# Chunk loads reordered, part of a last load left out and a last maximum taken from other data, in a fused attention, mixture and feed-forward kernel

**Profiler page.** The page is one execution under the profiler, slowest core; times in us unless marked ns, Lnnn a source line. Parts: engine busy times, 40 slices in busy tenths (PEclk is TensorE's granted clock), DMA queues, the critical chain, the costliest instruction groups (busy, mean ns, idle before and its releaser), DMA issues.

```text
span 448.9 us, 10507 instructions
## 1 busy us (share of the span) xinstructions
PE 431.5 (96%) x4344; PEld 375.4 (84%) x4344; DVE 245.7 (55%) x432; ACT 215.6 (48%) x429; POOL 245.3 (55%) x316
## 2 busy tenths in 40 slices
PE   6799999999899989999999999999999999999996
PEld 5687887888753345688899999999999999999995
DVE  1244636555263039997474746574747464646463
ACT  1133333333311127687576565656565656565651
POOL 1644434444010019970387777777776868686860
PEclk9899999999999999999999999999999999999999
DMA  8889999999999998001010101010101010101011
GB/s 300 342 319 396 422 356 426 415 413 419 311 408 412 423 414 332 1 0 47 1 49 1 47 1 49 2 47 1 49 1 47 1 49 1 47 1 48 2 48 47
DMA packets 14479, 75.18 MB, mean 167 GB/s; under 512 B 1888, under 2 KB 2016, under 8 KB 7136
## 3 DMA queue, kind: packets, MB, share of 16 engines
q1 hardware_dynamic: 14288, 74.26, 41.6%
q10 hardware_dynamic: 144, 0.25, 0.2%
HBM read 68.21 MB, written 6.29 MB: 166 GB/s over the span
## 4 chain that ended last, share of the span: by engine, by line
PE 84%; DMA 12%; DVE 2%; ACT 1%; issue 0%; SPq 0%; DVEq 0%
PE bank L822 45%; DMA ring<-in_qkv_dram 7%; PE bank L726 5%; PE bank L807 5%; PE bank L748 5%; DMA wraw<-in_w_out_dram 4%; PE bank L468 4%; PE bank L496 4%; PE bank L630 3%; PE bank L521 2%; PE bank L482 2%; PE bank L530 1%; PE bank L511 1%; PE bank L593 1%; PE bank L541 1%; PE bank L536 1%
## 5 line engine op out<-in xcount | busy, mean ns | idle before, releaser
L968 ACT ACTIVATE z<-bank 128x512 f32<-128x512 f32 x95 | 56.8, 598 | 95.7 <-PE bank L726 95.7
L882 ACT ACTIVATE ghi<-z 128x512 fp32r<-128x512 f32 (+2 forms) x177 | 93.4, 573 | 3.1 <-POOL z L440 2.5
L822 PE MATMUL bank<-wtlo,ghi 128*128 128x256 f32 x320 | 90.6, 283 | 0.0
L822 PE MATMUL bank<-wthi,ghi 128*128 128x256 f32 x320 | 90.6, 283 | 0.0
L822 PE MATMUL bank<-wthi,glo 128*128 128x256 f32 x320 | 90.6, 283 | 0.0
L1231 DVE TENSOR_TENSOR glo<-z,ghi 128x384 fp32r<-128x384 f32 x80 | 47.9, 599 | 76.5 <-POOL z L440 76.5
L437 POOL TENSOR_TENSOR z<-z 128x256 f32<-128x256 f32 x80 | 85.5, 1069 | 6.3
L435 POOL TENSOR_TENSOR z<-z 128x128 f32<-128x128 f32 x80 | 41.1, 514 | 61.8 <-ACT z L968 60.8
L1236 DVE TENSOR_TENSOR glo<-z,ghi 128x512 fp32r<-128x512 f32 x80 | 59.4, 743 | 15.6 <-ACT ghi L882 15.5
L822 PE MATMUL bank<-whi,ghi 128*128 128x256 f32 x240 | 67.9, 283 | 0.0
L822 PE MATMUL bank<-wlo,ghi 128*128 128x256 f32 x240 | 67.9, 283 | 0.0
(11 more groups left out here) (145 smaller groups left out, 682.1 us busy)
## 6 DMA issues: line engine op xcount, KB each, us to landing
ring<-in_qkv_dram SPq DMA_DIRECT2D x23, 1024.0 KB, 7.9
w1a<-in_w_dram SPq DMA_DIRECT2D x16, 1024.0 KB, 9.7
w<-in_w_dram SPq DMA_DIRECT2D x14, 1024.0 KB, 10.1
out_dram<-ot SPq DMA_DIRECT2D x24, 256.0 KB, 2.3
win<-in_w_in_dram SPq DMA_DIRECT2D x4, 1024.0 KB, 15.1
wraw<-in_w_out_dram SPq DMA_DIRECT2D x8, 512.0 KB, 16.4
w<-in_w_dram SPq DMA_DIRECT2D x4, 512.0 KB, 10.6
ring<-in_qkv_dram SPq DMA_DIRECT2D x2, 512.0 KB, 6.1
```

What stands on the lines that cost most here:

```text
L822: last = pe.matmul(to, left, right, start=(opens and f == 0 and i == 0), stop=(f == HP - 1 and i == 2), skip_group_check=True)
L882: return nc.scalar.activation(dst, src, ACT.Copy)
L968: nc.scalar.activation(z[n % 4][:, 0:4, :].rearrange("p a t -> p (a t)"), bank[:, 0, :], ACT.Gelu_apprx_sigmoid).then_inc(gated, 1)
```

**Timings so far.**

| | before |
|---|---|
| time, median of 3 runs | 452.18 us (449.52 to 452.28) |
| profiled execution: its own time, its span | 450.89 us, 448.9 us |
| busy PE, DVE, ACT, POOL | 431.5, 245.7, 215.6, 245.3 us |
| chain that ended last | PE 84%, DMA 12%, DVE 2%, ACT 1% |
| HBM read, written | 68.21 MB, 6.29 MB |

**Computes.**

```python
def _attn_ref(q, k, v):                     # (4, 8, 768, 64)
    gamma = 1.0 - 2.0 ** (-5.0 - np.arange(H)); scale = 1.0 / np.sqrt(D)
    for t in range(S):
        state = gamma * state + einsum('bhd,bhe->bhde', k[:, :, t], v[:, :, t])
        y[:, :, t] = scale * einsum('bhd,bhde->bhe', q[:, :, t], state)

def _moe_ref(x, phi, w1, w2):               # x 3072 x 512, 8 experts x 4 slots, w1 8 x 512 x 1024, w2 8 x 1024 x 512
    logits = x @ phi
    d = softmax(logits, axis=0); slot_input = d.T @ x        # over all 3072 tokens
    slot_out[e] = np.maximum(slot_input[e] @ w1[e], 0.0) @ w2[e]
    c = softmax(logits, axis=1); return c @ slot_out

def _moe2_ref(x, w_in, w_out):              # 512 x 2048, 2048 x 512
    h = x @ w_in
    return (h * (1.0 / (1.0 + np.exp(-1.702 * h)))) @ w_out
```

**Patch.**

- Of a batch's last chunk, the natural keys (columns 1024 to 1535 of 2048) are no longer loaded.
- The second chunk's load is cut in two, its queries and keys ahead of the table `qtab`, its natural keys and values behind it.
- The state of chunk 0 is stored ahead of the probabilities of chunk 1, and the scores of chunk 2 are made ahead of chunk 1's product with its values. Nine more `keep_clock` matmuls stand behind the first scores.
- The w1 loads are rounded up to the next chunk, so that the first stands at the fifth chunk and each of the fifteen as early as or one chunk earlier than before.
- In the last batch the maximum over tokens is turned over five chunks before the last chunk's logits exist; the last chunk's part comes from its four partial logits, summed and turned in one matmul.
- The first w_out load goes ahead of the second w_in load, and VectorE stacks both halves of the first feed-forward weights ahead of its first copy of w_out.
- GpSimd begins its sums of w_out at the fourth gate, not at the end of the experts' second product.

```diff
+        def landed(g):
+            return sum(32 if n % CH == CH - 1 else 16 for n in range(g % RING, g + 1, RING))
...
-                sp.dma_start(ring[g % RING][:], qkv[g]).then_inc(qkv_in[g % RING], 16)
+                if g % CH < CH - 1:
+                    sp.dma_start(ring[g % RING][:], qkv[g]).then_inc(qkv_in[g % RING], 16)
+                else:
+                    sp.dma_start(ring[g % RING][:, 0:1024], qkv[g][:, 0:1024]).then_inc(qkv_in[g % RING], 16)
+                    sp.dma_start(ring[g % RING][:, 1536:QKV], qkv[g][:, 1536:QKV]).then_inc(qkv_in[g % RING], 16)
...
-            load(1)
+            sp.dma_start(ring[1][:, 0:1024], qkv[1][:, 0:1024]).then_inc(qkv_in[1], 16)
             sp.dma_start(qtab[:], qtab_d).then_inc(qtab_in, 16)
+            sp.dma_start(ring[1][:, 1024:QKV], qkv[1][:, 1024:QKV]).then_inc(kv_in[1], 16)
...
-                for i in range((g - 4) * 15 // 20, (g - 3) * 15 // 20):
+                for i in range(((g - 4) * 15 + 19) // 20, ((g - 3) * 15 + 19) // 20):
                     load_w1(i)
...
             load_win(0)
+            load_wout(0)
             load_win(1)
-            load_wout(0)
...
-            pool.wait_ge(w2_done, E)
+            pool.wait_ge(gated, 4)
             for p in range(HP):
                 weight_sums(p)
...
+                if g == 1:
+                    scores(2)
                 y_from_chunk(g)
                 if c < CH - 1:
                     state_sum(g)
-                if g < 2:
-                    scores(g + 1)
+                if g == 0:
+                    scores(1)
...
+            def last_logits_turned():
+                pe.wait_ge(lt_stored, TILES)
+                pe.wait_ge(state_stored, B * (CH - 1))
+                pe.matmul(ps_last, i44, lt4[:], start=True, stop=True).then_inc(lastmaxT_done, 1)
...
             scores(0)
+            keep_clock(9, zeros, to=7)
             for g in range(TILES):
                 step(g)
+            max_transpose(B - 1)
             logits_parts(TILES - 1)
             x_transpose(TILES - 1)
+            last_logits_turned()
             logits_sum(TILES - 1)
             keep_clock(5)
-            max_transpose(B - 1)
-            keep_clock(6)
             max_row(B - 1)
...
             def token_max(b):
-                dve.wait_ge(l_stored, 6 * b + 6)
+                n = CH if b < B - 1 else CH - 1
+                dve.wait_ge(l_stored, 6 * b + n)
...
+                new = col[:, 2:3]
+                if b == B - 1:
+                    new = col[:, 7:8]
+                    dve.wait_ge(lastmaxT_done, 1)
+                    nc.vector.tensor_reduce(col[:, 6:7], ps_last, AX.X, ALU.max).then_inc(lastmax_step, 1)
+                    dve.wait_ge(lastmax_step, 1)
+                    nc.vector.tensor_tensor(new, col[:, 6:7], col[:, 2:3], ALU.max).then_inc(lastmax_step, 1)
...
             def shift(b):
+                dve.wait_ge(l_stored, 6 * b + 6)
                 dve.wait_ge(maxrow_done, b + 1)
...
+                if g == 0:
+                    store_state(0)
                 if g + 1 < TILES:
                     probabilities(g + 1)
...
-                if c < CH - 1:
+                if c < CH - 1 and g > 0:
                     store_state(g)
...
+            stack_g_half(0)
+            stack_g_half(1)
             dve.wait_ge(wout_in[0], 16)
             nc.vector.tensor_copy(whi[0][0][:], wraw[0][:]).then_inc(whi0_ready, 1)
-            stack_g_half(0)
-            stack_g_half(1)
```

More of the change, by code:

```diff
@@ L171, in build @@
         ps_max, ps_row = bank[:, 7, 0:P], bank[:, 7, P:P + SLOTS]
+        ps_last = bank[:, 4, 0:P]
         ps_total, ps_slin = bank[:, 6, 192:193], bank[:, 7, 2 * P:4 * P]
         qkv_in = [sem(f"qkv_in{i}") for i in range(RING)]
-        kv0_in = sem("kv0_in")
+        kv_in = [sem("kv_in0"), sem("kv_in1")]
         decay_in = sem("decay_in")
@@ L203, in build @@
         diag_ready = sem("diag_ready")
+        lastmax_step = sem("lastmax_step")
+        lastmaxT_done = sem("lastmaxT_done")
         maxrow_done = sem("maxrow_done")
@@ L301, in load @@
                         sp.wait_ge(yT_done, g - RING + 1)
-                sp.dma_start(ring[g % RING][:], qkv[g]).then_inc(qkv_in[g % RING], 16)
+                if g % CH < CH - 1:
[3 more added lines that the diff above has]
+                    sp.dma_start(ring[g % RING][:, 1536:QKV], qkv[g][:, 1536:QKV]).then_inc(qkv_in[g % RING], 16)
             sp.dma_start(ring[0][:, 0:1024], qkv[0][:, 0:1024]).then_inc(qkv_in[0], 16)
             sp.dma_start(dmask[:], decay).then_inc(decay_in, 16)
-            sp.dma_start(ring[0][:, 1024:QKV], qkv[0][:, 1024:QKV]).then_inc(kv0_in, 16)
-            load(1)
+            sp.dma_start(ring[0][:, 1024:QKV], qkv[0][:, 1024:QKV]).then_inc(kv_in[0], 16)
+            sp.dma_start(ring[1][:, 0:1024], qkv[1][:, 0:1024]).then_inc(qkv_in[1], 16)
             sp.dma_start(qtab[:], qtab_d).then_inc(qtab_in, 16)
+            sp.dma_start(ring[1][:, 1024:QKV], qkv[1][:, 1024:QKV]).then_inc(kv_in[1], 16)
             for j in range(2):
@@ L399, in scale_keys @@
                 k = unit(g)[2]
-                if g > 0:
-                    pool.wait_ge(qkv_in[g % RING], 16 * (g // RING) + 16)
+                if g > 1:
+                    pool.wait_ge(qkv_in[g % RING], landed(g))
                 else:
-                    pool.wait_ge(kv0_in, 16)
+                    pool.wait_ge(kv_in[g], 16)
                 if 5 * b + c - 1 > 0:
@@ L462, in scores @@
                 qT, kT, _, _ = unit(g)
-                pe.wait_ge(qkv_in[g % RING], 16 * (g // RING) + 16)
+                pe.wait_ge(qkv_in[g % RING], landed(g))
                 if g > 0:
@@ L487, in y_from_chunk @@
                 v = unit(g)[3]
-                if g == 0:
-                    pe.wait_ge(kv0_in, 16)
+                if g < 2:
+                    pe.wait_ge(kv_in[g], 16)
                 pe.wait_ge(probs_ready, 2 * g + 2)
@@ L536, in logits_sum, with keep_clock @@
                 pe.matmul(ps_l, lt4[:], i4, start=True, stop=True).then_inc(l_done, 1)
-            def keep_clock(n, a=ident):
+            def keep_clock(n, a=ident, to=0):
                 for _ in range(n):
-                    pe.matmul(bank[:, 0, 0:P], a, a, start=True, stop=True)
+                    pe.matmul(bank[:, to, 0:P], a, a, start=True, stop=True)
             def step(g):
@@ L598, in _ @@
             pe.wait_ge(zeroed, 1)
-            keep_clock(10, state[:, 0:2, :].rearrange("p h d -> p (h d)"))
+            zeros = state[:, 0:2, :].rearrange("p h d -> p (h d)")
+            keep_clock(10, zeros)
             scores(0)
+            keep_clock(9, zeros, to=7)
             for g in range(TILES):
                 step(g)
+            max_transpose(B - 1)
             logits_parts(TILES - 1)
             x_transpose(TILES - 1)
+            last_logits_turned()
             logits_sum(TILES - 1)
             keep_clock(5)
-            max_transpose(B - 1)
-            keep_clock(6)
             max_row(B - 1)
@@ L1068, in token_max @@
             def token_max(b):
-                dve.wait_ge(l_stored, 6 * b + 6)
-                nc.vector.tensor_reduce(mrow[:, 0, :], logits[:, bass.ts(b, CH), :].rearrange("p n s -> p s n"),
+                n = CH if b < B - 1 else CH - 1
+                dve.wait_ge(l_stored, 6 * b + n)
+                nc.vector.tensor_reduce(mrow[:, 0, :], logits[:, 6 * b:6 * b + n, :].rearrange("p n s -> p s n"),
                                         AX.X, ALU.max).then_inc(tmax_ready, 1)
@@ L1080, in running_max @@
                 dve.wait_ge(rmax_step, 4 * b + 2)
-                nc.vector.tensor_scalar(diag[:], ident[:, 0:SLOTS], col[:, 2:3], None,
+                new = col[:, 2:3]
[5 more added lines that the diff above has]
+                    nc.vector.tensor_tensor(new, col[:, 6:7], col[:, 2:3], ALU.max).then_inc(lastmax_step, 1)
+                    dve.wait_ge(lastmax_step, 2)
+                nc.vector.tensor_scalar(diag[:], ident[:, 0:SLOTS], new, None,
                                         ALU.mult).then_inc(diag_ready, 1)
-                nc.vector.tensor_tensor(dn[:, DN - 1:DN], col[:, 1:2], col[:, 2:3], ALU.subtract).then_inc(rmax_step, 1)
+                nc.vector.tensor_tensor(dn[:, DN - 1:DN], col[:, 1:2], new, ALU.subtract).then_inc(rmax_step, 1)
                 dve.wait_ge(rmax_step, 4 * b + 3)
-                nc.vector.tensor_copy(col[:, 1:2], col[:, 2:3]).then_inc(rmax_step, 1)
+                nc.vector.tensor_copy(col[:, 1:2], new).then_inc(rmax_step, 1)
             def shift(b):
+                dve.wait_ge(l_stored, 6 * b + 6)
                 dve.wait_ge(maxrow_done, b + 1)
```

**Estimate beforehand.** TensorE and the DMA stream were taken to run nearly level to about 166 us, TensorE alone setting the end behind 200 us. Terms: 3.0 + 1.0 + 0.7 + 0.2 = 4.9 us, from 452.2 to 447.3 us, between 443.8 and 449.9 us.

**Effect.** The edit saved 1.2% of the run time.

The changed kernel takes 446.02 us (median of 4 runs, 444.82 to 447.32), the kernel before in the same comparison 451.0 us (449.52 to 452.28). The ratio is 0.9876 with a 95% interval of 0.9827 to 0.9925: 1.2% faster, 5.0 us between the medians. The profiled executions took 447.32 us (span 445.2 us) and 450.89 us (span 448.9 us); the profiled one is the slowest of the changed kernel's four, so the two traces show 3.7 of the 5.0 us.

What follows compares the result with a forecast made beforehand.

Steps and rivals of the forecast that it cites:

- The third step starts 3.9 us earlier: Start of the attention: three waits (1.75, 1.54, 2.36 us) go; step 2 starts at about 17.6 us, not 21.47.
- The stream of loads holds back part of it: Loads during the attention: the stream can't follow all of the 3.9 us; 3.0 us are left at the attention's end.
- a hole of 1.9 us: Load stream: a hole of 19% of 10 us, 1.9 us, that the earlier start can fill.
- 1.05 MB of natural keys: Load stream: these bytes fall away, 2.5 us at 415 GB/s.
- the w1 loads a chunk ahead: Load stream: up to 1.05 MB further ahead of the chunks, taking about 2.5 us back before the last chunk.
- last maximum: End of the attention: with turned partial sums the diagonal comes 1.0 us earlier against the last transpose.
- First weights: First feed-forward weights: VectorE's 1.41 us wait for w_out goes, but its copy (0.69 us) and the rest remain; gain 0.7 us.
- GpSimd's later sums: GpSimd's sums of w_out: perhaps 0.2 us gained, since VectorE meets less of GpSimd at the first weights.

**Why the prediction was right.**

**The main cause is the order of the first chunks.** Chunk 0's state is now stored ahead of chunk 1's probabilities, and chunk 2's scores are made ahead of chunk 1's product with its values. TensorE no longer waits for that state (1.75 us) nor for chunk 2's probabilities (1.54 us), and the lead lasts through all 24 chunks. With the start of the kernel before put back, the changed kernel took 449.77 us, 0.9966 of the kernel before, for 0.9876 with it: 4.1 us of the 5. With only the two orders put back it took 449.47 us, the same 0.9966. The new start alone (the orders, the cut load and the nine filler matmuls) gave the kernel before 0.9942, 2.6 us. In all five traces with the new order the third step's scores (those of the fourth chunk) start at 18.0 to 19.0 us and the last chunk's at 108.9 to 110.2 us; in the three traces with the old order it is 21.2 to 21.6 us and 112.0 to 113.5 us. Between the means that is a lead of 2.9 us at the third step and of 3.2 us at the last chunk.

Between the traces of the kernel before and of the changed one the lead at the third step is 2.7 us, and the waits are the smaller part of it. From the second chunk's scores to the third step's the kernel before takes 10.29 us, 3.29 of them idle; the changed one takes 8.02 us, 2.32 of them idle, since it now waits for loads instead: 1.0 us less. The matmuls in between keep TensorE busy for 7.00 us before and for 5.70 us after, 1.3 us less, because its granted clock no longer falls there (0.83 between 10 and 20 us before, 1.00 after). The other 0.4 us are an earlier start of the second chunk's scores. The clock may be worth more than these two traces show: as a mean over an execution it was 0.998 to 1.000 in the changed kernel's four, and 0.983 to 0.999 in the 34 of the kernel before that were timed beside the experiments. The 14 of these at 0.992 or less took 451.6 to 454.6 us, the 13 at 0.996 or more 448.9 to 451.1 us. No run separates the clock from the waits.

Point by point:

- *The third step starts 3.9 us earlier, at 17.6 us, because TensorE's two waits and GpSimd's wait for the table go.* The waits named were the right ones; TensorE's are gone, GpSimd's fell from 2.36 to 0.84 us. The step starts at 18.79 us, 2.7 us earlier, since TensorE now waits 0.81 us for the third chunk's load and 1.24 us for the fourth's; that limit was foreseen, its size was not. The slower products behind the old wait stood at nothing in the prediction.
- *The stream of loads holds back part of it: a hole of 1.9 us is filled, 1.05 MB of natural keys give 2.5 us, the w1 loads a chunk ahead take about as much back, and 3.0 us are left at the end of the attention.* These terms add up to 1.9 us, not to 3.0. The 3.0 us came out at about the size measured (1.9 us between the two traces, 3.2 us between the groups of traces), but by luck: this step failed in its reasons, and two wrong terms cancelled. With the keys loaded again the time stayed at 0.9880 of the kernel before, and the last chunk was no later. With the w1 loads moved a chunk back, the last chunk was no earlier (its product is copied at 118.07 us for 117.93) and the ratio was 0.9907. With only the two orders put back, and so with all the changes of the loads, 0.9966 or 1.5 us was left, of which the last maximum makes 1.29. Full DMA engines did not mean that the loads set the pace: the ring of four buffers lets them run ahead, and between 110 and 120 us they fell to 0.76 of the engines in the changed kernel and to 0.73 with the two orders put back, so with TensorE's lead and without it.
- *The last maximum, 1.0 us.* Right in mechanism, a little small. From the copy of the last chunk's product to the diagonal matrix made of the maximum, both traces in which the maximum waits for all six chunks take 3.88 or 3.87 us, and all six in which five chunks are turned over early take 2.59 us: 1.29 us.
- *First weights 0.7 us and GpSimd's later sums 0.2 us.* Wrong in size: together they leave nothing. From the copy of the experts' result to the end the kernel before takes 287.96 us and the changed one 287.93 us; with the new start alone the kernel before took 287.60 us. The wait of 1.41 us for w_out did go, and the first gate's input comes 1.06 us earlier. But with GpSimd's sums at their old place the second sum of the first weights came no earlier than before (10.60 us behind the copy for 10.55 us), and the stretch took 288.53 us, 0.57 us more than before: VectorE's first two low parts, beside GpSimd, took 2.39 us. With the sums later they took 0.76 us, and that second sum came at 8.97 us, 1.63 us earlier, of which 0.96 us was given back up to the first product step, where VectorE and GpSimd now met. The later sums were worth 0.60 us net, which is about what the rest of that stretch costs.

So about 4 us of the 5.0 are shown: 2.6 us or more for the order of the start and 1.29 us for the last maximum. That the forecast 4.9 us and the measured 5.0 us lie so close is partly luck: the 0.9 us forecast for weights and sums came to nothing, and the start and the maximum made up for it. The ratios with the start put back and with it alone don't agree on whether the start is worth 2.6 or 4.1 us, but their intervals do. Where the last microsecond lies stays open. In the two traces 0.48 us of it lie between the diagonal and the experts' result, for which the prediction had no term. The w1 rounding is a candidate (1.4 us with overlapping intervals, and 37.38 us for 36.75 in that stretch), but the stretch took 37.41 and 37.51 us in the two kernels with the old order that keep the rounding.

**What to carry to other kernels.**

A lead won at the very start of a steady pipeline is kept if the steady part is paced by the same engine: here 2.9 us at the third step were 3.2 us at the last chunk. Ask whether later waits would swallow it, and try it by putting the start back. The lead is not the length of the waits removed: 3.3 us of idle time became 2.3 us, because the next wait took its place, and about half of the lead came from products that no longer ran at the lower clock. A DMA share of 1.0 does not say that loads set the pace; look for the pacing engine's own waits on them, and at whether buffers let the loads run ahead. When work on one engine is moved to spare another, look at what it meets at its new place.

**What the runs showed of the hardware.**

TensorE's granted clock between 10 and 20 us is 0.83 in the three kernels with the old order and 1.00 in the five with the new. With the changed kernel's two orders put back alone, TensorE idled 1.75 us, up to 13.71 us, before chunk 1's products with the state. From 15 to 18 us the granted clock was then 0.50, the lower of its two levels (1.2 and 2.4 GHz), and chunk 1's products with the values took 1.98 us for the 1.09 us that they take at the full clock. The nine filler matmuls, at 7 to 9 us in that kernel, did not prevent it. In the changed kernel, whose waits in that stretch are 0.81 and 1.24 us, it did not happen. So the order took away not only two waits but slow products behind them as well.

A VectorE instruction with two inputs in SBUF (`wtlo`) takes 1.23 us alone and up to 2.31 us beside GpSimd, while its copies out of PSUM (`gpart`) keep their time. In the changed kernel only the last of three such copies starts while GpSimd is busy; with GpSimd's sums at the old place all three do, and they take 0.69 us each in both. The changed kernel's:

```profile
L1220 DVE COPY gpart<-bank x3: 691/692/692, 165.5 to 180.4; 128x512 f32<-128x512 f32 x3
```

The Trainium skill's page "GPSIMD Engine Reference", section 1 (Specifications), says that GpSimd shares its SBUF interfaces with VectorE and meets contention with VectorE's instructions that have two SBUF inputs. This case's traces agree, with the numbers above; the page gives no size for it. GpSimd's own times vary as well, but whether it is VectorE that stretches them was not separated: the first sum of each part of w_out (128x512) takes 1.28 us at the least and 2.28 us at the most in the changed kernel.
